# Nine matrix products instead of ten in the second product of a two-layer network, with the low gates added on GpSimd

## What was changed

Let A, B, C be the three blocks of 64 output channels, g0 and g1 the two gate tiles of a unit (128 hidden channels each), and W0, W1 their weights. The low gates g0' and g1' add g0'W0 + g1'W1, which is 6 blocks of 64 columns, or 3 matmuls of 128. Before it took 4, and part of one of them was of no use. The new form uses, for block A, (g0' + g1')W0 + g1'(W1 - W0), and for block B, (g0' + g1')W1 + g0'(W0 - W1). Block C stays as it was.

- GpSimd makes the sum g0' + g1' (128 x 512) for each unit but the last, where VectorE makes it, and the differences of weights once for each of 16 weight pieces. The accumulating DMAs that GpSimd issued for four pieces are gone, and so is its share of the first product's weights; VectorE now makes that.
- A stage now has three sum banks, X, Y and Z, in a ring of four: X holds C and A, Y holds B and C, Z holds A and B. Each block is the sum of two halves in different banks. ScalarE copies X with its halves swapped into SBUF and one half of Y; VectorE adds the rest.
- The second product of unit v comes 3 periods after its first product up to period 31, and 4 from there on. In a period the second product (9 pairs) stands whole before the first (9 pairs). The upper row half runs 7 matmuls ahead of the lower one, both in the same order of banks.
- Layer one and layer two share the input tiles xs; the second staging tile of the weights of the second product is loaded by three DMAs of a piece. The periods of some convolution steps move.

The diff, cut:

```diff
...
-    LAG = 3
     NG = 3
+    LEAD = 7
+    SHORT = 3
+    LONGER = GROUP * NPAIR
...
+    def second_of(u):
+        if u == LONGER:
+            return None
+        return u - SHORT if u < LONGER else u - SHORT - 1
...
-        wo = [sb(f"wo{l}", [P, 2 * NPAIR, 2 * D], F32R) for l in range(2)]
...
+        gsum = sb("gsum", [P, 2, TOK], F32R)
...
-        acc = [ctx.enter_context(nc.psum_tensor(f"acc{i}", [P, 2, TOK], F32)) for i in range(2)]
+        ring = ctx.enter_context(nc.psum_tensor("ring", [P, 4, TOK], F32))
...
+        def bank_x(s):
+            return ring[:, (0 - s) % 4, :]
+
+        def bank_y(s):
+            return ring[:, (1 - s) % 4, :]
+
+        def bank_z(s):
+            return ring[:, (2 - s) % 4, :]
...
+            def differences(q):
+                eng.wait_ge(s_stgo[q % NSTG], 48 * (q // NSTG + 1))
+                eng.wait_ge(s_woh, 2 * (q + 1))
+                eng.tensor_tensor(wo_at(q, 13), stg_out(q, 3), wo_at(q, 10).bitcast(F32), ALU.subtract)\
+                   .then_inc(s_wod, 1)
+                eng.tensor_tensor(wo_at(q, 8), stg_out(q, 2), wo_at(q, 11).bitcast(F32), ALU.subtract)\
+                   .then_inc(s_wod, 1)
+                eng.tensor_tensor(two(wo_at(q, 3, 2), 1), two(stg_out(q, 2, 2), 1),
+                                  two(wo_at(q, 0, 8), 7).bitcast(F32), ALU.subtract).then_inc(s_wod, 1)
+
+            def gate_sum(u):
+                eng.wait_ge(s_glo, u + 1)
+                if u >= 2:
+                    eng.wait_ge(s_mm2, u - 1)
+                eng.tensor_tensor(gsum[:, u % 2, :], glo[:, u % NG, 0:TOK].bitcast(F32),
+                                  glo[:, u % NG, TOK:2 * TOK].bitcast(F32), ALU.add).then_inc(s_gsum, 1)
...
             def hi_out(q):
...
-                    eng.activation(wt[:, :, D:D + REST], stg_out(q)[:, :, P:D], ACT.Copy, scale=-1.0)\
-                       .then_inc(s_neg, 1)
+                eng.wait_ge(s_stgo[q % NSTG], 48 * (q // NSTG + 1))
...
-            def swap_rest(s):
-                a = acc[s % 2]
-                if s < NSTAGE - 1:
-                    eng.wait_ge(s_mm2, NPAIR * (s + 1))
-                else:
...
-                    eng.wait_ge(s_tail, s)
-                eng.activation(swap[LOW, :], a[HIGH, 1, :], ACT.Copy).then_inc(s_swap, 1)
...
+                    eng.wait_ge(s_first1, first_layer_before(s))
+                    eng.wait_ge(s_x2lo, 2 * first_layer_before(s))
+                if second_layer_before(s):
+                    eng.wait_ge(s_store, 32 * second_layer_before(s))
+                eng.activation(main[HIGH, :], bank_x(s)[LOW, :], ACT.Copy).then_inc(s_fromx, 1)
+                eng.activation(main[LOW, :], bank_x(s)[HIGH, :], ACT.Copy).then_inc(s_fromx, 1)
+
+            def from_y(s):
+                eng.wait_ge(s_tail, s + 1)
+                eng.activation(main[HIGH, :], bank_y(s)[LOW, :], ACT.Copy).then_inc(s_fromy, 1)
 
             def x2_hi_a(s):
-                eng.activation(as_made(x_of(1, chunk(s))[:, 0, :]), by_sixteen(acc[s % 2][:, 0, :]), ACT.Copy)\
+                eng.wait_ge(s_main, s + 1)
+                eng.activation(as_made(x_of(chunk(s))[:, 0, :]), by_sixteen(main[:, :]), ACT.Copy)\
                    .then_inc(s_first1, 1)
...
             def low_out(q):
...
+                eng.wait_ge(s_stgo[q % NSTG], 48 * (q // NSTG + 1))
+                eng.wait_ge(s_woh, 2 * q + 1)
+                eng.tensor_tensor(pairs(wo_at(q, 1, 6), 2), pairs(stg_out(q, 0, 6), 2),
+                                  pairs(wo_at(q, 9, 4), 1).bitcast(F32), ALU.subtract).then_inc(s_wol, 1)
...
 
@@ -686,47 +711,47 @@
                     eng.wait_ge(s_endhi, t + 1)
                     eng.tensor_tensor(end_part(glo, t), gate_part(t), end_part(ghi, t).bitcast(F32), ALU.subtract)\
                        .then_inc(s_endlo, 1)
...
-                eng.tensor_copy(res, acc[s % 2][:, 0, :]).then_inc(s_first2, 1)
+                last = NUNIT - 1
+                eng.wait_ge(s_endlo, 2)
+                eng.wait_ge(s_mm2, last - 1)
+                eng.tensor_tensor(gsum[:, last % 2, :], end_part(glo, 0).bitcast(F32), end_part(glo, 1).bitcast(F32),
+                                  ALU.add).then_inc(s_endsum, 1)
...
+                eng.wait_ge(s_y, NPAIR * (s + 1))
+                eng.wait_ge(s_fromx, 2 * s + 1)
                 if s:
                     eng.wait_ge(s_x2hi, 2 * first_layer_before(s))
                     eng.wait_ge(s_x2lo, 2 * first_layer_before(s))
...
+                    eng.tensor_tensor(as_made(tail[HIGH, :]), by_sixteen(bank_y(s)[HIGH, :]),
...
+                    eng.tensor_tensor(tail[HIGH, :], bank_y(s)[HIGH, :], main[HIGH, :], ALU.add).then_inc(s_tail, 1)
...
+            def sum_main(s):
+                eng.wait_ge(s_mm2, NPAIR * (s + 1))
+                eng.wait_ge(s_fromy, s + 1)
+                eng.wait_ge(s_fromx, 2 * s + 2)
+                eng.tensor_tensor(main[:, :], bank_z(s), main[:, :], ALU.add).then_inc(s_main, 1)
...
+            def x_free(s):
+                if s >= 2:
+                    eng.wait_ge(s_main, s - 1)
+                elif s == 1:
+                    eng.wait_ge(s_fn, 3)
+
+            def y_free(s):
+                if s:
+                    eng.wait_ge(s_fromx, 2 * s)
+
+            def z_free(s):
+                if s:
+                    eng.wait_ge(s_fromy, s)
+                else:
+                    eng.wait_ge(s_fn, 3)
...
+            def second(v, rows, bank, n, stop=False):
+                s, j = divmod(v, NPAIR)
+                to = [bank_x, bank_y, bank_z][bank](s)
+                k = [[9, 6, 12], [0, 11, 8], [2, 4, 10]][bank][n] * REST
+                if n < 2:
+                    mv = ghi[rows, v % NG, n * TOK:(n + 1) * TOK]
+                elif bank == 2:
+                    mv = gsum[rows, v % 2, :]
                 else:
-                    wk, xk = [(0, 0), (0, 1), (2, 0), (1, 2)][n]
-                    wt, mv = w[rows, j, wk * PW + t * P:wk * PW + (t + 1) * P], xs[rows, xk, :]
-                return eng.matmul(hidden_part(u, t), wt, in_turn(mv), start=t == home and n == 0,
-                                  stop=t == home and n == 4 if u < LAG else t != home and n == 3)
...
+                    t = 1 - bank
+                    mv = glo[rows, v % NG, t * TOK:(t + 1) * TOK]
+                return eng.matmul(to, wo[layer(s)][rows, j, k:k + P], in_turn(mv),
+                                  start=rows != LOW and j == 0 and n == 0, stop=stop)
...
+            def high_rows():
+                for u in range(SHORT, NUNIT + 1):
+                    v = second_of(u) if u < NUNIT else NUNIT - SHORT - 1
+                    if v is not None:
+                        s, j = divmod(v, NPAIR)
+                        gate_ready(v)
+                        for n in range(3):
...
+                            if n == 2:
+                                low_ready(v)
+                            last = second(v, HIGH, 0, n)
+                            if n == 2:
+                                last.then_inc(s_highx, 1)
+                            yield
+                        for n in range(3):
+                            if n == 0 and j == 0:
+                                y_free(s)
+                            elif n == 0:
+                                eng.wait_ge(s_y, v)
...
+                                eng.wait_ge(s_mm2, v)
+                            if n == 2:
+                                eng.wait_ge(s_gsum, v + 1)
+                            last = second(v, HIGH, 2, n)
+                            if n == 2:
+                                last.then_inc(s_highz, 1)
+                            yield
+                    if u == NUNIT:
+                        return
+                    input_ready(u)
+                    for n in range(4):
+                        weights_ready(u, n)
+                        rest_ready(u, n)
+                        last = first(u, HIGH, 0, n, n == 0, False)
+                        if n == 3:
+                            last.then_inc(s_high0, 1)
+                        yield
+                    for n in range(5):
+                        weights_ready(u, n)
+                        last = first(u, HIGH, 1, n, n == 0, False)
...
+            def low_rows():
...
+                    if u == NUNIT:
+                        return
+                    eng.wait_ge(s_high0, u - SHORT + 1)
+                    for n in range(5):
+                        first(u, LOW, 0, n, False, n == 4)
+                        yield
+                    eng.wait_ge(s_high1, u - SHORT + 1)
+                    for n in range(4):
+                        last = first(u, LOW, 1, n, False, n == 3)
+                        if n == 3:
+                            last.then_inc(s_hid, 1)
+                        yield
...
+            def second_whole(v):
+                both, end = slice(0, P), v == NUNIT - 1
+                if end:
```

(113 more changed lines are left out.)

418 lines of the change are left out of this document (152 added, 266 removed).

## The computation

```python
w = softmax(weight, axis=-1)                       # 8 heads x 7 taps
x = conv(x_padded, w)                              # (8192, 192)
h = x @ moe_w_in;   g = h / (1 + exp(-h));                   x = g @ moe_w_out
h = x @ moe2_w_in;  g = where(h > 0, h, exp(min(h, 0)) - 1); return g @ moe2_w_out
```

## Where the time went without the edit

| | value |
|---|---|
| time, median of 3 (range) | 1066.48 us (1066.27 to 1066.63) |
| span of the profiled execution | 1065.0 us |
| PE busy | 1060.6 us, 100%, 9728 matmuls |
| VectorE (DVE) busy | 772.2 us, 73% |
| ScalarE (ACT) busy | 638.6 us, 60% |
| GpSimd (POOL) busy | 15.8 us, 1% |
| chain that ended last | PE 100% |
| granted TensorE clock | full in all 40 slices |

### One profiled run, no edit

One profiled execution on the slowest core, in us unless ns is written; L12 is line 12 of the kernel. 1 busy time (PEld: TensorE's weight loads), 2 busy tenths in 40 slices (PEclk: granted clock), 3 DMA queues, 4 the chain that ended last, 5 costly groups with the idle time before them and its releaser, 6 DMA issues.

```text
span 1065.0 us, 22927 instructions
## 1 busy us (share of the span) xinstructions
PE 1060.6 (100%) x9728; PEld 1055.5 (99%) x9728; DVE 772.2 (73%) x932; ACT 638.6 (60%) x753; POOL 15.8 (1%) x23
## 2 busy tenths in 40 slices
PE   9999999999999999999999999999999999999998
PEld 8999999999999999999999999999999999999998
DVE  7866679888756637988876654898887664488777
ACT  8767765545566756454666566645465666564544
POOL 2300000000000000000000000000000000000000
PEclk9999999999999999999999999999999999999999
DMA  6510100001000000000110000000011000000000
GB/s 195 104 33 16 54 1 1 17 16 31 16 17 16 17 1 2 11 6 16 31 31 1 17 17 1 1 16 12 6 31 31 2 1 1 1 1 17 12 5 31
DMA packets 19571, 22.28 MB, mean 21 GB/s; under 512 B 3088, under 2 KB 14352, under 8 KB 19472
## 3 DMA queue, kind: packets, MB, share of 16 engines
q1 hardware_dynamic: 16992, 19.64, 6.4%
q0 software_dynamic: 2176, 0.79, 0.7%
q10 hardware_dynamic: 304, 0.40, 0.1%
HBM read 14.52 MB, written 6.29 MB: 20 GB/s over the span
## 4 chain that ended last, share of the span: by engine, by line
PE 100%; ACT 0%; issue 0%; DVE 0%
PE acc L871 51%; PE hid L851 47%; PE acc L1002 1%; PE acc L1009 0%; PE acc L980 0%; PE acc L851 0%; PE acc L968 0%; PE acc L971 0%; PE acc L970 0%; ACT stg L442 0%; DVE zero L545 0%
## 5 line engine op out<-in xcount | busy, mean ns | idle before, releaser
L851 PE MATMUL hid<-x,wi 64*128 64x512 f32 x4335 | 658.8, 376 | 0.0
L851 PEld LDWEIGHTS hid<-x,wi 64*128 64x128 f32 x4335 | 546.5, 186 | 0.8 <-ACT x L402 0.3
L871 PE MATMUL acc<-ghi,wo 64*128 64x512 f32 x3036 | 518.1, 376 | 0.0
L871 PE MATMUL acc<-glo,wo 64*128 64x512 f32 x2024 | 409.2, 376 | 0.0
L871 PEld LDWEIGHTS acc<-ghi,wo 64*128 64x128 f32 x3036 | 406.6, 186 | 0.5 <-issue 0.4
L664 DVE TENSOR_TENSOR glo<-g,ghi 128x1024 fp32r<-128x1024 f32 x214 | 261.3, 1221 | 188.9 <-ACT g L508 136.7
L508 ACT ACTIVATE g<-hid 128x1024 f32<-128x1024 f32 x213 | 217.4, 1020 | 163.8 <-PE hid L851 163.8
L871 PEld LDWEIGHTS acc<-glo,wo 64*128 64x128 f32 x2024 | 292.3, 186 | 0.5 <-DVE glo L653 0.4
L492 ACT ACTIVATE ghi<-hid 128x1024 fp32r<-128x1024 f32 x125 | 127.9, 1023 | 168.1 <-PE hid L851 167.8
L672 DVE SCALAR_TENSOR_TENSOR g<-hid,g 128x1024 f32<-128x1024 f32 x87 | 106.5, 1225 | 3.0
L670 DVE TENSOR_SCALAR g<-g 128x1024 f32<-128x1024 f32 x87 | 60.4, 694 | 60.6 <-ACT g L508 60.4
(11 more groups left out here) (90 smaller groups left out, 370.9 us busy)
## 6 DMA issues: line engine op xcount, KB each, us to landing
stg<-w_in SPq DMA_DIRECT2D x16, 256.0 KB, 3.4
outT<-stg SPq DMA_DIRECT2D x16, 256.0 KB, 2.0
xa<-x_rows SPq DMA_DIRECT2D x15, 259.0 KB, 3.0
stg<-w_out SPq DMA_DIRECT2D x16, 192.0 KB, 4.2
outT<-tail SPq DMA_DIRECT2D x16, 128.0 KB, 2.3
xb<-x_rows SPq DMA_DIRECT2D x30, 65.5 KB, 2.7
wo<-w_out POOLq DMA_DIRECT2D x4, 128.0 KB, 4.8
xa<-x_rows ACTq DMA_DIRECT2D x1, 259.0 KB, 2.7
```

What stands on the lines that cost most here:

```text
L851: return eng.matmul(hidden_part(u, t), wt, in_turn(mv), start=t == home and n == 0, stop=t == home and n == 4 if u < LAG else t != home an ...
L871: return eng.matmul(acc[s % 2][:, bank, :], wt[rows, 2 * j + t, cols], in_turn(mv), start=leads and j == 0 and n == 0, stop=not leads and ...
```

## Timing with the edit

New time over old: 1.067, so slower.

The changed kernel takes 1138.22 us (median, 1136.18 to 1139.27) against 1066.38 us for the kernel before, a ratio of 1.067 with a 95% interval of 1.066 to 1.069. It is 72 us slower, though TensorE executes 9219 matmuls instead of 9728.

A forecast was written before the change was run, and what follows sets the result against it. The prediction took TensorE to bound the kernel from end to end. It summed 1066.5 - 55.2 for removed matmuls + 5 for additions at end, start and stage ends to about 1016 us, between 1009 and 1038.

The forecast's parts named there:

- outside case: GpSimd's 256 sums, if over 2 us each, delay VectorE's 0.69 us operation every unit: about 1085 us; slower had chance 0.11.
- one pair of 19 goes from each unit: On TensorE, 506 matmuls at 0.1079 us go, 54.6 us, plus 0.6 for three whole ones: minus 55.2 us.
- VectorE needs 3.14 us of a period of 3.88 us: In layer two, VectorE's 0.69 + 1.23 + 1.22 us fit the period of 18 pairs, so added work lies mostly beside the path.
- at the start plus 2 to 3 us: At the start GpSimd prepares weight differences beside its sums, 679 ns for a 64x128 subtraction: plus 2 to 3 us.
- the two banks of a first product must come back within 4.3 us: Hid pair back about 20 pairs after it is full; Exp, VectorE's two operations and their sum, 2.94 us, fit.
- 1 to 2 us for stage ends: Allowance for stalls at stage ends: 1 to 2 us added to the kernel's time.

## Review

### Why the prediction was wrong

The forecast was 1016 us, 5% faster. The kernel took 1138.2 us, 6.7% slower than 1066.4. The main cause is the one the forecast priced as its outside case: the sums on GpSimd hold up VectorE. With the sum cut to 16 of its 512 columns and nothing else changed, which leaves most of the sums out of the result, the kernel took 1074.1 us, 64 us less. The second cause, which the forecast did not have, is that the next chunk's input is made too late. With the convolution's steps put back by about a period it took 1108.3 us, 30 us less. With both taken away it took 1043.2 us, 95 us less and 2.2% faster than before. That is still 27 us above the forecast and outside its range, for the start and the stage ends.

- *The forecast said: one pair of 19 goes from each unit, 55 us, all on the path that sets the end.* The price of a pair was right: an undisturbed unit fell from 4.10 to 3.88 us, 0.22 us for two matmuls at 0.108 us. That holds only as long as TensorE sets the pace.
- *The forecast said: VectorE needs 3.14 us of a period of 3.88 us, so what is added lies mostly beside the path.* This is the step that failed. The 3.14 us were measured while GpSimd stood idle. Layer two's gate begins on VectorE with a minimum of 0.69 us that reads only SBUF, and the sum becomes ready just ahead of it and blocks it for its own 1.27 us. The minimum took 1.27 us on average and 1.67 where a sum was already running. With the rest of its work, the convolution above all, VectorE set the pace of layer two: 34.4 us for 8 units. In the last stages, with no convolution left, 8 units took 31.4 us in spite of the sums. With the same sums started only after the minimum, beside an operation that reads PSUM, the kernel took 1096.6 us, 41.6 us less, and layer two ran at 31.4 us for 8 units.
- *The outside case was a sum of over 2 us, with the minimum behind it in every unit, 0.3 to 0.6 us too much for VectorE and 1085 us in all; slower was given a chance of 0.11.* Its mechanism was right, and its price, 69 us above the forecast, is near the 64 us that the length of the sums cost. That the two are so near is in part luck. The sum is shorter than feared, 1.27 us, and the placing of the sums was worth 41.6 us, which is 0.43 us for each of the 96 units of layer two that have convolution beside them; the remainder lies in layer one and in waits of TensorE for the sums themselves, which the case left out. In layer one all of VectorE's gate work and convolution reads SBUF, and a sum on VectorE itself, 0.69 us, is cheaper than one on GpSimd, 1.27 us: with the convolution's steps already earlier, moving the sums to VectorE took 2 us from 32 units. The chance was too low: before the change GpSimd had nothing to do in the steady stretch, so its profile was no evidence that the two engines run side by side.
- *The forecast said: at the start plus 2 to 3 us.* The first 32 units took 179.7 us instead of 132.8. Three things met. The last part of the next chunk's input comes a period later, in a period that also prepares weights, and TensorE stood idle for 5.5 to 7.1 us at three stage ends; after that its matmuls came every 0.43 us instead of 0.22 for some us, at the lower clock. Sums stood in GpSimd's program behind weight differences that waited up to 5.8 us for ScalarE. And the first unit's third bank is free only after the third unit's gate, 2.7 us of idle time, again followed by the lower clock. The forecast had read none of the moved periods against TensorE's new order.
- *The forecast said: the two banks of a first product must come back within 4.3 us, which fits; 1 to 2 us for stage ends.* The first part was right: without the sums' length units in the middle of a stage of layer two took 3.88 us. The second was too small. At each stage end of layer two the third bank waits for ScalarE's copy out of the second, and the unit takes 4.2 us instead of 3.88. Over all stages that is about 10 us (an estimate from 0.33 us at each of 31 stage ends).
- What stays open: the best version, with all of this moved, matmuls on zeros in TensorE's first long wait and no sums in the first 8 units, took 1038.4 us, some 27 us above the 1011.3 us that the removed matmuls alone would give. Of these 7.9 us are in the first 8 units (39.0 us against 31.1), 2.6 us in the next 24, and 14.5 us in the 216 behind them, at stage ends and where layer one follows layer two. In the first 8 units VectorE is busy for 34 of the 40 us from 10 to 50 us; how much each of weights, convolution and gates has in their loss was not told apart.

### What to carry over

An idle engine is not free help when it blocks the busy one: count the time of a GpSimd instruction as time in which a VectorE instruction that reads only SBUF stands still, and start it under one that reads PSUM, if it is no longer than that one. In the kernel before, two additions of 1.54 us started under an operation of 1.23 us made the next one 0.4 us longer and the kernel slower, 1091.6 instead of 1085.5 us. Here that placing in layer two, sums of layer one on VectorE, and inputs made a period earlier turned a kernel of 1138.2 us into one of 1043.7 us, against 1066.5 before. When an order on TensorE is moved forward, check every producer that was placed by the old one, and put work with late inputs behind, not ahead of, what TensorE waits for.

### What the runs showed of the hardware

- The blocking works both ways, and nothing here looks like a sharing of bandwidth. A minimum issued 0.06 us after a GpSimd sum's start ended 0.56 us after the sum's end, and a sum issued beside a running convolution step took 1.72 us instead of 1.27. The layer-two gate operation with one operand in PSUM took 1225 ns with and without a sum beside it. Whether it is the operand in PSUM or the kind of the operation that spares it, no run here separates.
- A GpSimd addition of 128x512 in fp32 that nothing held up took 1.26 to 1.28 us, and two of 128x256 took 1.54 us.
- After 2.7 us without matmuls the mean granted clock was 0.50, the lower of its two levels, in the window from 20 to 25 us, whose first 1.4 us are the end of the gap. With matmuls on zeros in the gap it stayed at 1.00 and the whole kernel was 4.5 us faster.
